# Gate by tanh, scores issued before own outputs, a short first scan, and seven dense products without use

**Profiler page.** One profiled execution on the slowest core, in us unless ns is written; L12 is line 12 of the kernel. 1 busy time (PEld: TensorE's weight loads), 2 busy tenths in 40 slices (PEclk: granted clock), 3 DMA queues, 4 the chain that ended last, 5 costly groups with the idle time before them and its releaser, 6 DMA issues.

```text
span 654.1 us, 10012 instructions
## 1 busy us (share of the span) xinstructions
PE 635.1 (97%) x3762; PEld 543.3 (83%) x3762; DVE 247.7 (38%) x381; ACT 162.5 (25%) x339; POOL 188.8 (29%) x189
## 2 busy tenths in 40 slices
PE   8987899999899999999999999999999999999997
PEld 4876777888688888888999898989989898998987
DVE  6589985333722242224232222312223131222222
ACT  3556643222322232223111111111111111111111
POOL 2567658628700000003840017700068000000000
PEclk7679999999799999999999999999999999999999
DMA  7466613202300000000320002300013000001011
GB/s 216 121 193 172 167 52 93 73 1 84 93 1 1 0 0 0 0 0 18 95 66 0 1 0 85 92 0 0 0 49 95 0 0 0 0 0 40 0 40 40
DMA packets 19896, 30.88 MB, mean 47 GB/s; under 512 B 3456, under 2 KB 12736, under 8 KB 19872
## 3 DMA queue, kind: packets, MB, share of 16 engines
q1 hardware_dynamic: 19728, 30.42, 15.9%
q10 hardware_dynamic: 144, 0.14, 0.1%
HBM read 28.43 MB, written 1.97 MB: 46 GB/s over the span
## 4 chain that ended last, share of the span: by engine, by line
PE 90%; DVE 7%; issue 1%; ACT 1%; DMA 0%; DVEq 0%; SPq 0%; ACTq 0%
PE bank L604 46%; PE bank L705 9%; PE bank L704 9%; PE bank L703 9%; PE bank L644 4%; PE bank L650 4%; PE bank L647 3%; DVE quo L933 2%; PE bank L476 2%; PE bank L521 1%; PE bank L464 1%; DVE quo L930 1%; DVE pr L890 1%; PE bank L507 1%; DVE qd L897 1%
## 5 line engine op out<-in xcount | busy, mean ns | idle before, releaser
L604 PE MATMUL bank<-xx,wab 128*128 (+1 forms) x960 | 236.5, 398 | 0.0
L604 PEld LDWEIGHTS bank<-xx,wab 128*128 128x128 f32 x960 | 180.2, 189 | 41.6 <-issue 0.2
L1009 DVE SCALAR_TENSOR_TENSOR act_l<-bank,act_h 128x512 fp32r<-128x512 f32 x96 | 66.3, 691 | 237.5 <-ACT act_h L820 237.5
L820 ACT ACTIVATE act_h<-bank 128x512 fp32r<-128x512 f32 x96 | 57.4, 598 | 283.3 <-PE bank L705 216.7
L320 POOL TENSOR_TENSOR wab<-raw,zeros 128x768 fp32r<-128x768 f32 (+2 forms) x32 | 40.3, 1260 | 190.8 <-PE bank L650 127.0
L604 PE MATMUL bank<-xx,ex 128*128 x384 | 92.7, 391 | 0.0
L604 PEld LDWEIGHTS bank<-xx,ex 128*128 128x128 f32 x384 | 70.9, 188 | 13.5
L969 DVE TENSOR_TENSOR prod<-prod,bank 128x512 f32<-128x512 f32 x36 | 24.7, 686 | 107.6 <-PE bank L604 107.6
L705 PE MATMUL bank<-ex,act_l 128*128 128x320 f32 x192 | 59.3, 309 | 0.0
L705 PE MATMUL bank<-wab,act_l 128*128 128x320 f32 x192 | 59.3, 309 | 0.0
L704 PE MATMUL bank<-ex,act_h 128*128 128x320 f32 x192 | 59.3, 309 | 0.0
(11 more groups left out here) (121 smaller groups left out, 685.7 us busy)
## 6 DMA issues: line engine op xcount, KB each, us to landing
raw<-w SPq DMA_DIRECT2D x16, 320.0 KB, 3.0
raw<-w SPq DMA_DIRECT2D x16, 256.0 KB, 2.6
nat_s<-nat SPq DMA_DIRECT2D x12, 324.0 KB, 4.9
qk_s<-qk SPq DMA_DIRECT2D x24, 160.0 KB
raw<-w SPq DMA_DIRECT2D x16, 128.0 KB, 2.7
tok<-o_gate SPq DMA_DIRECT2D x6, 320.0 KB, 5.3
raw<-w_out SPq DMA_DIRECT2D x6, 320.0 KB, 3.1
raw<-w_a SPq DMA_DIRECT2D x4, 384.0 KB, 3.3
```

Of the source, the lines that this page charges most:

```text
L604: last = nc.tensor.matmul(psum, a, b, start=start and i == 0, stop=stop and i == len(passes) - 1)
L820: nc.scalar.activation(act_h[:, f % 2, :], bank[f % 4][:, :], ACT.Relu).then_inc(hh_ready, 1)
L1009: nc.vector.scalar_tensor_tensor(act_l[:, f % 2, :], bank[f % 4][:, :], 0.0, act_h[:, f % 2, :].bitcast(F32), ALU.max, ALU.subtract).then_ ...
```

**Old kernel.**

| what | value |
|---|---|
| time, median of 3 runs | 655.27 us (655.24 to 655.54) |
| time of the profiled execution | 655.85 us |
| span of the profiled execution | 654.1 us |
| TensorE busy | 635.1 us (97%) |
| VectorE busy | 247.7 us (38%) |
| ScalarE busy | 162.5 us (25%) |
| GpSimd busy | 188.8 us (29%) |
| mean granted TensorE clock | 0.977 |

**Reference program.**

```python
for t in range(S):                       # per batch and head
    m_new = np.maximum(f_gate[t] + m, i_gate[t])
    f_stab, i_stab = np.exp(f_gate[t] + m - m_new), np.exp(i_gate[t] - m_new)
    C = f_stab * C + i_stab * outer(v[t], k[t])
    n = f_stab * n + i_stab * k[t]
    denom = np.maximum(np.abs(n @ q[t]), 1.0)
    y[t] = 1 / (1 + np.exp(-o_gate[t])) * (C @ q[t]) / denom
x = y as 1536 tokens x 320
x = ((x @ w_a) * (x @ w_b)) @ w_out      # inner width 1536
out = sum over 4 experts e of p[:, e] * (relu(x @ w1[e]) @ w2[e])   # inner width 1024
```

**Patch.**

- The output gate is tanh(o/2) + 1, which is twice the sigmoid, in place of the exponential of -o; the denominator is doubled to match. VectorE forms gate times numerator and the reciprocal of the denominator on 128x8 values; the product of both moves to GpSimd (`gate_outputs`).
- `turn_outputs` waits until VectorE has read the numerator (`num_read`), no longer for the finished tokens.
- On TensorE the scores of step n+1 stand ahead of the own outputs of step n, `exponents(n + 2, 0)` ahead of the turning of step n's outputs, and `turn_x` at the start of a step. ScalarE takes the exponentials of the queries before it copies the outputs.
- The first scan covers 128 of the 768 positions; a second one does the rest. ScalarE copies the first key terms, and some fills go to GpSimd.
- The input gates are loaded from ScalarE's queue and the constants from SyncE's; the second values load stands ahead of a wait.
- Fewer weight pieces are loaded and split within the attention (two steps in three).
- Seven products of 128x512 without use stand in TensorE's work: four ahead of step 0 (three before), three in step 0 (none before).

```diff
             warm_up(8)
             pe.wait_ge(const_ready, 2)
             exponents(0, 0)
+            turn_early_terms(0)
             exponents(0, 1)
...
+            scores(0)
+            warm_up(4)
+            exponents(1, 0)
+            pe.wait_ge(ucol_first, 1)
+            turn_early_terms(1)
```

```diff
             def step(n):
                 more = n + 1 < STEPS
+                if 0 <= n - FIRST_TURN < TPB:
+                    turn_x(n - FIRST_TURN)
                 if more:
-                    exponents(n + 1, 0)
-                    if 0 <= n - FIRST_TURN < TPB:
-                        turn_x(n - FIRST_TURN)
                     exponents(n + 1, 1)
...
                 if n >= FIRST_MEMORY:
                     carried_outputs(n)
+                if more:
+                    scores(n + 1)
+                    if n + 1 < FIRST_MEMORY:
+                        warm_up(3)
+                    else:
+                        query_exponents(n + 1)
                 own_outputs(n)
                 if n < STEPS - 2:
                     update(n)
-                if more:
-                    scores(n + 1)
-                    if n + 1 >= FIRST_MEMORY:
-                        query_exponents(n + 1)
+                if n + 2 < STEPS:
+                    exponents(n + 2, 0)
                 if more:
                     turn_outputs(n)
```

```diff
             def turn_outputs(n):
                 pe.wait_ge(ot_copied, n + 1)
                 if n > 0:
-                    pe.wait_ge(x_ready, n)
+                    pe.wait_ge(num_read, n)
```

```diff
-                nc.scalar.activation(o, o, ACT.Exp, scale=-1.0).then_inc(ogate_ready, 1)
+                nc.scalar.activation(o, o, ACT.Tanh, scale=0.5).then_inc(ogate_ready, 1)
```

```diff
             def normalise(n):
...
                 dve.wait_ge(num_ready, n + 1)
-                nc.vector.tensor_scalar(den[:, b, :], nq, -1.0, 1.0, ALU.mult, ALU.max).then_inc(den_ready, 1)
-                dve.wait_ge(den_ready, 4 * n + 1)
-                nc.vector.tensor_tensor(den[:, b, :], den[:, b, :], nq, ALU.max).then_inc(den_ready, 1)
-                dve.wait_ge(den_ready, 4 * n + 2)
                 dve.wait_ge(ogate_ready, n + 1)
-                nc.vector.scalar_tensor_tensor(full, y, 1.0, den[:, b, :].rearrange("p (h a) -> p h a", a=1).to_broadcast([P, H, D]),
-                                               ALU.add, ALU.mult).then_inc(den_ready, 1)
-                dve.wait_ge(den_ready, 4 * n + 3)
-                nc.vector.reciprocal(quo[:, b, :], quo[:, b, :]).then_inc(den_ready, 1)
-                dve.wait_ge(den_ready, 4 * n + 4)
-                nc.vector.tensor_tensor(y, num[:, :, 0:D], full, ALU.mult).then_inc(x_ready, 1)
+                if n >= 2:
+                    dve.wait_ge(x_ready, n - 1)
+                nc.vector.tensor_scalar(den[:, b, :], nq, -2.0, 2.0, ALU.mult, ALU.max).then_inc(den_ready, 1)
+                dve.wait_ge(den_ready, 3 * n + 1)
+                nc.vector.scalar_tensor_tensor(den[:, b, :], nq, 2.0, den[:, b, :], ALU.mult, ALU.max).then_inc(den_ready, 1)
+                nc.vector.scalar_tensor_tensor(full, y, 1.0, num[:, :, 0:D], ALU.add, ALU.mult).then_inc(num_read, 1)
+                dve.wait_ge(den_ready, 3 * n + 2)
+                nc.vector.reciprocal(den[:, b, :], den[:, b, :]).then_inc(den_ready, 1)
```

```diff
-            def repeat_rest(n):
+            def gate_outputs(n):
...
+                pool.wait_ge(num_read, n + 1)
+                pool.wait_ge(den_ready, 3 * n + 3)
+                share = den[:, b, :].rearrange("p (h a) -> p h a", a=1).to_broadcast([P, H, D])
+                nc.gpsimd.tensor_tensor(y, quo[:, b, :].rearrange("p (h d) -> p h d", h=H), share, ALU.mult).then_inc(x_ready, 1)
                 pool.wait_ge(x_ready, n + 1)
                 nc.gpsimd.tensor_copy(tok[:, at + DM:at + XW], tok[:, at + 2 * P:at + DM]).then_inc(rest_twice, 1)
...
-                repeat_rest(n - 1)
-                mlp_piece(n - 1)
+                gate_outputs(n - 1)
+                if n % 3 != 0:
+                    mlp_piece(piece)
+                    piece += 1
+            for n in range(STEPS - 3, STEPS):
+                gate_outputs(n)
+                mlp_piece(piece)
+                piece += 1
```

```diff
-            nc.vector.tensor_tensor_scan(g_m[:, 1:S + 1], g_f[:, :], g_i[:, :], NEG, ALU.add, ALU.max).then_inc(m_ready, 1)
-            dve.wait_ge(m_ready, 1)
+            then(nc.vector.tensor_tensor_scan(g_m[:, 1:P + 1], g_f[:, 0:P], g_i[:, 0:P], NEG, ALU.add, ALU.max))
...
+            nc.vector.tensor_tensor_scan(g_m[:, P + 1:S + 1], g_f[:, P:S], g_i[:, P:S], g_m[:, P:P + 1], ALU.add, ALU.max).then_inc(m_ready, 1)
+            dve.wait_ge(m_ready, 1)
```

More of the change, by code:

```diff
@@ L75, in _build @@
         e_t = sb("e_t", [2 * H, FIRST], F32, attn)
-        e_c = sb("e_c", [2 * H, P], F32, attn)
+        e_c = sb("e_c", [P, P], F32, attn)
         e_cb = sb("e_cb", [2 * H, 2, P], F32, attn)
@@ L107, in _build @@
         ucol = sb("ucol", [P, NC * 2 * H], F32, attn)
-        fill = sb("fill", [P, BLK], BF16, attn)
+        fill = sb("fill", [P, P], BF16, attn)
         attn.close()
@@ L159, in _build @@
         gates_in, late_gates_in, consts_in, probs_in, stored = sem("gates_in"), sem("late_gates_in"), sem("consts_in"), sem("probs_in"), sem("stored")
-        zeros_ready, fill_ready = sem("zeros_ready"), sem("fill_ready")
+        zeros_ready, fill_ready, e_c_clear, cum_clear = sem("zeros_ready"), sem("fill_ready"), sem("e_c_clear"), sem("cum_clear")
         gate_in = [sem(f"gate_in{c}") for c in range(NC)]
@@ L169, in _build @@
         late_step, late_decays, late_c, late_u, late_u_turned = sem("late_step"), sem("late_decays"), sem("late_c"), sem("late_u"), sem("late_u_turned")
-        late_parts, late_cum_in, ucol_ready = sem("late_parts"), sem("late_cum_in"), sem("ucol_ready")
+        late_parts, late_cum_in, ucol_first, ucol_ready = sem("late_parts"), sem("late_cum_in"), sem("ucol_first"), sem("ucol_ready")
         exps_ready, scores_ready, decay_ready = sem("exps_ready"), sem("scores_ready"), sem("decay_ready")
@@ L175, in _build @@
         ps_clear, ot_copied, num_ready, den_ready = sem("ps_clear"), sem("ot_copied"), sem("num_ready"), sem("den_ready")
-        x_ready, rest_twice = sem("x_ready"), sem("rest_twice")
+        num_read, x_ready, rest_twice = sem("num_read"), sem("x_ready"), sem("rest_twice")
         xt_ready, xh_ready, xl_ready = sem("xt_ready"), sem("xh_ready"), sem("xl_ready")
@@ L231, in _ @@
             sp.dma_start(g_f[:, :], gates[1]).then_inc(gates_in, 16)
-            sp.dma_start(g_i[:, :], gates[0]).then_inc(gates_in, 16)
+            sp.dma_start(cst[:, :], consts).then_inc(consts_in, 16)
             def load_piece(kind, slot, e=0):
@@ L269, in _ @@
             load_queries(1)
+            load_values(1)
             sp.wait_ge(m_ready, 1)
@@ L272, in _ @@
             sp.dma_start(l_m[:, :], g_m[:, FIRST + 1:S + 1].rearrange("h (c t) -> h c t", t=P)).then_inc(late_m_in, 16)
-            load_values(1)
             load_output_gates(0)
@@ L279, in _ @@
             load_output_gates(1)
+            sp.wait_ge(cum_clear, 1)
             sp.wait_ge(late_parts, 1)
@@ L290, in _ @@
                     load_output_gates(n // 2)
-                load_mlp_piece(piece)
-                piece += 1
+                if n % 3 != 1:
+                    load_mlp_piece(piece)
+                    piece += 1
             sp.dma_start(prob[:, :, :], probs.rearrange("(n p) e -> p n e", p=P)).then_inc(probs_in, 16)
@@ L311, in _ @@
             nc.gpsimd.memset(zeros[:, :], 0.0).then_inc(zeros_ready, 1)
+            nc.gpsimd.memset(e_c[:, :], 0.0).then_inc(e_c_clear, 1)
             for slot in range(4):
                 nc.gpsimd.memset(qk_s[:, slot, 0, :, :], 0.0).then_inc(gaps_clear, 1)
+            nc.gpsimd.memset(cum3[:, :, :, :], 0.0).then_inc(cum_clear, 1)
             pool.wait_ge(zeros_ready, 1)
@@ L374, in decay_memory @@
                 nc.gpsimd.tensor_tensor(mem_left[:, b], mem[:, b], eg_last[:, b].to_broadcast([P, PAIRS, V1]), ALU.mult).then_inc(mem_left_ready, 1)
-            def repeat_rest(n):
-                at = ((n % 2) * NC + n // 2) * XW
+            def gate_outputs(n):
+                b, at = n % 2, ((n % 2) * NC + n // 2) * XW
+                y = tok[:, at:at + DM].rearrange("p (h d) -> p h d", h=H)
+                pool.wait_ge(num_read, n + 1)
+                pool.wait_ge(den_ready, 3 * n + 3)
+                share = den[:, b, :].rearrange("p (h a) -> p h a", a=1).to_broadcast([P, H, D])
+                nc.gpsimd.tensor_tensor(y, quo[:, b, :].rearrange("p (h d) -> p h d", h=H), share, ALU.mult).then_inc(x_ready, 1)
                 pool.wait_ge(x_ready, n + 1)
@@ L413, in _ @@
             late_sums()
+            piece = 0
             for n in range(1, STEPS - 2):
@@ L418, in _ @@
                     weigh_values(n + 1)
-                repeat_rest(n - 1)
-                mlp_piece(n - 1)
```

(71 more changed lines are left out.)

**After the run.** Change in run time: -3.2%.

The changed kernel takes 634.4 us (median of 4 runs, 632.48 to 634.63) against 655.25 us (655.11 to 655.54). The ratio is 0.9675, with a 95% interval from 0.9656 to 0.9694: 3.25% faster. The forecast was 640 us, from 633 to 649. The profiled execution took 634.53 us, with a span of 632.7 us (654.1 us before) and a mean granted clock of 0.997 (0.977 before).

The account below looks back on a forecast made before the run. VectorE was taken to limit the steady attention steps, with a slow clock earlier. Gains of 5 + 8.5 + 1.4 + 2 = 17 us, against 0.9 and about 1 us, gave 655.3 - 15 = 640 us, between 633 and 649.

Parts of the forecast that it names:

- largest term: TensorE's clock in two slow stretches, 9 to 26 and 35 to 44 us: 8.5 of 11.5 us counted as gain.
- the short scan: Before the first gate sums: a scan of about 0.35 us in place of 1.75, itself giving 1.4 us.
- the products without use: In TensorE's early work: four more useless products than before cost 0.9 us; products fill later waits, helping the clock.
- The first fall of the clock: Clock 0.51 from 9 to 26 us, after TensorE's 1.23 us wait for gate sums; full clock saves 8.3 us.
- The second fall: Clock 0.62 from 35 to 44 us, after TensorE stood behind the reciprocal; full clock saves 3.2 us.
- idle time from 26 to 44 us: Attention steps from 26 to 44 us: idle time removed, counted as a gain of about 2 us.
- The steady steps: From 55 to 96 us: VectorE limits; lighter gating lets TensorE set about 5.3 us a step, gaining 5 of 6.4 us.
- The wait in the first dense block: First dense block: about 1 us lost, as GpSimd splits the ninth weight piece only after the last gating.
- The slow case: Attention steps: tanh and exponential reload ScalarE's table, two 1.28 us loads a step, about 7 us steps, near 662 us; slower 0.03.

**Why the prediction was right, and where it was not.**

The time and its direction were right: 640 us forecast, 634.4 us measured, inside the range of 633 to 649. Its account of the largest term was wrong, and the gain is 20.9 us where 15 were counted. An estimate of where the rest came from: both slow stretches went to full clock, which is 11.5 us by the prediction's own figures where it counted 8.5; the short scan gave up to 3.2 us in place of 1.4; and the 0.9 us set against the products without use was not found.

**The main cause.** TensorE limits the attention after the change and keeps its own pace there: steps 2 to 9 take 5.2 to 5.5 us each in place of 5.5 to 8.1, at a granted clock of 1.00 in place of about 0.5 in two stretches. No single edit makes the 20.9 us. Four do, and their effects overlap: the light gating, the new order of work within a step, the short scan, and one that neither the list of changes nor the prediction has. This last one lets the products of the first exponents (those of the first token block) read 128 rows in place of 16, of which 112 are zeros. The table has each edit undone in the changed kernel, or put alone into the kernel before; the last column has the start of the second product group of the first dense block in the profiled executions.

| edit | time, us | against | dense layers start |
|---|---|---|---|
| old order within a step | 644.67 | 634.4: +10.3 | +12.3 |
| 16 rows again | 640.48 | 634.4: +6.1 | +6.7 |
| long scan again | 637.61 | 634.4: +3.2 | +3.3 |
| seven products out | 634.75 | 634.4: +0.35, within the spread | +0.7 |
| light gating alone | 645.38 | 655.31: -9.9 | -9.0 |
| 128 rows alone | 648.18 | 656.02: -7.8 | -4.8 |

The light gating was not undone in the changed kernel. The new order of the first loads was not tested; the gates' scan starts 0.5 us earlier with it (3.34 us, 3.85 before).

**The first fall of the clock.** The prediction laid it to TensorE's 1.23 us wait for the first gate sums, and expected the short scan to remove it. That step failed. With the long scan put back TensorE waited 1.17 us and the clock stayed at 1.00. With 16 rows put back TensorE idled neither in the 6 us before the fall nor during it, and the clock was 0.50 for 13 us. With 128 rows and nothing else, the kernel before no longer had the fall, though TensorE still waited 1.4 us. What lets the clock fall at 9 us is that TensorE's work just before is products over 16 of its 128 rows. The Trainium skill, "TensorE: Matmul & The Clock Gate", "Part 1: The HAM clock gate (the "warmup" mystery)", says that the clock is set by how busy TensorE has been recently. Here busy time alone does not tell: the records show TensorE busy 6.00 of 6 us before the fall with 16 rows, and 4.62 of 6 us with 128 rows and no fall. The size came out near (8.3 us if the stretch ran at full clock; 6.7 and 4.8 us measured up to the dense layers), since it came from the length of the stretch and not from its cause. That the forecast holds with this term in it is luck: the edit that earned it was in the change unnoticed. The prediction read the diff for waits and passed over an edit that changes no wait and, at full clock, little work.

**The second fall.** It was laid to the wait behind the 128x320 reciprocal. The runs agree: TensorE had waited 1.62 us for work that stood behind it, and with the light gating alone the stretch from 35 to 44 us went from 0.62 to 1.00. TensorE's idle time from 26 to 44 us, counted at 2 us, is gone too: it is busy for all 18 us.

**The steady steps.** I said that the lighter gating lets TensorE set the pace at about 5.3 us and that this gives 5 us. Pace and size were right: 5.22 us a step, and 5.54 us where tokens are turned; steps 6 to 9 together went from 27.6 to 22.1 us, 5.4 us less. But the gating alone brings only the middle steps there (5.47 us). The late ones stood at 6.39 us with it, and steps 6 to 9 gained 2.0 us of the 5.4, because TensorE then waited 0.8 us in each for the way from scores over probabilities to decayed queries. That wait went only with the new order. The prediction gave the order no price of its own; in fact it is the costliest part to undo, since it also keeps a 3.6 us wait of GpSimd for the first weight piece away from TensorE. With the old order of all three engines that wait reached TensorE as 6.05 us of idle time, and the clock was 0.50 from about 31 to 37 us.

**The products without use.** I counted 0.9 us against them and some of the clock for them. Neither was found, as far as runs that spread over 5 us can tell. Without them the clock stayed at 1.00 up to the dense layers; TensorE is 0.5 us earlier at step 3 and then waits for queries still on their way, with the DMA busy 0.95 of the time from 26 to 35 us.

**The short scan.** I counted 1.4 us by the difference of the two scans, which take 1.75 and 0.41 us; putting the long one back costs 3.2 us. In that trace 1.7 us lie in the pace of TensorE's first work, which differs from run to run with the short scan too, so how much of them the scan causes is open.

**The wait in the first dense block.** I counted 1 us for the ninth weight piece; TensorE waited 1.59 us. The old wait behind the large reciprocal went in exchange, so that from the start of step 11's products to the dense block's second group it is 10.3 us after the change and 9.8 us before: a net loss of 0.5 us. With the light gating alone, where GpSimd splits a piece in every step, it is 8.4 us, so the late piece takes most of what the gating would give there.

**The slow case.** I feared table loads for tanh. The trace has a single one of 1.28 us, at 1.21 us. That agrees with the Trainium skill, "ScalarE: Activation LUTs", "Table sets: the hidden batching unit", which puts exp and tanh in one set.

**What to carry to other kernels.**

When the clock falls while TensorE is fully busy, look at which rows the products before the fall use, not only at gaps; padding a small contraction with zeros cost no measurable time at full clock (1.05 us for eight products of 128 rows, 1.15 us for 16) and was worth 4.8 us in the one kernel and 6.7 us in the other, up to the dense layers. Lighten the limiting engine and reorder together: the lighter gating alone left the late steps at 6.39 us, and with the new order they took 5.54. Take filler products out again once the clock holds, and see whether they still earn anything. When an edit's worth is read from the whole time, compare the stretch it acts on as well: 3.0 of the 7.8 us between the kernel before and the one with 128 rows lay in the dense layers, which the edit does not touch.

**What the runs showed that I had not expected.**

- The clock follows more than busy time. Two groups of eight products over 16 rows were followed by a fall from 1.00 to 0.50 at about 9 us in three kernels, one of which had no gap at all; over 128 rows there was no fall there in any of five, two of which had a gap of 1.2 to 1.4 us. This is one trace per kernel. The other runs give only the mean clock, and it does not follow their times: with 128 rows alone, runs at 0.987 took 648.25 and 648.41 us and one at 0.997 took 648.11; with 16 rows again, the run at 0.997, too high a mean for 13 us at half the clock, was the slowest with 642.79 us. The times hold all the same: no run with 16 rows is as fast as any with 128 in either pair of kernels.
- The pace of the first products is half of the later one although the granted clock reads 1.00 there. The eight products of 128x512 at the start take 3.59 us in the changed kernel, 0.45 us each; four later ones take 1.04 us. When the full pace sets in varies: before 4.9 us in the profile of the changed kernel, at about 7 us in that without the seven products, whose work up to there is the same. An estimate from these two: 2.1 us at half pace are worth about 1 us of a run's time.
- Between the first two dense blocks TensorE waits, and this blurs comparisons of the attention. In four traces (the kernel before, the changed kernel, the long scan, no products) it waits 2.9 us and the clock falls behind it, to 0.71 and 0.50 in two stretches of 2 us in the changed kernel. In the four others it waits 2.3 us and the clock stays at 1.00. From the dense layers' milestone to the end the first four take 551.8 to 552.9 us, the others 549.9 to 550.1; hence the two columns of the table differ by up to 3 us. Why the wait is longer in some traces is open. Of the four runs of the changed kernel, three at a mean clock of 0.997 took 634.28 to 634.63 us, and one at 0.999 took 632.48 us.
